# Convolution stage of a three-stage kernel: the next group's transposes and low parts ahead of the row numbers, exponentials ahead of the reads

## The diff under test

On TensorE the rank sums of group i-2 move from ahead of the transposes of group i-1 to behind them and behind the second convolution part. On VectorE the low parts of group i-1 go ahead of the row numbers of group i-2. On ScalarE the exponentials of group i-1 go ahead of the four reads of group i. No instruction is added, dropped or resized.

```diff
 # TensorE
                         conv(i, b, k, 0)
-                        if not static or i >= 2:
-                            ranks(i - 2, b, (k - 2) % GB)
                         if not static or i >= 1:
                             transpose(i - 1, b, (k - 1) % GB, 0)
                             transpose(i - 1, b, (k - 1) % GB, 1)
                         conv(i, b, k, 1)
+                        if not static or i >= 2:
+                            ranks(i - 2, b, (k - 2) % GB)
                         if not static or i >= 1:
                             logits(i - 1, b, (k - 1) % GB)
                         conv(i, b, k, 2)
                         conv(i, b, k, 3)
                     steps(pe, step)
-                    ranks(NG - 2, B - 1, GB - 2)
                     transpose(NG - 1, B - 1, GB - 1, 0)
                     transpose(NG - 1, B - 1, GB - 1, 1)
+                    ranks(NG - 2, B - 1, GB - 2)
 # ScalarE
                             hi_xt(i - 1, b, (k - 1) % GB, 0)
                             hi_xt(i - 1, b, (k - 1) % GB, 1)
+                            exps(i - 1, b, (k - 1) % GB)
                         for v in range(4):
                             read_conv(i, b, k, v)
-                        if not static or i >= 1:
-                            exps(i - 1, b, (k - 1) % GB)
                         metas(i, b, k)
 # VectorE
+                        if not static or i >= 1:
+                            lo_xt(i - 1, b, (k - 1) % GB, 0)
+                            lo_xt(i - 1, b, (k - 1) % GB, 1)
                         if not static or i >= 2:
                             dest(i - 2, b, (k - 2) % GB)
                         if not static or i >= 1:
-                            lo_xt(i - 1, b, (k - 1) % GB, 0)
-                            lo_xt(i - 1, b, (k - 1) % GB, 1)
                             route(i - 1, b, (k - 1) % GB)
                     steps(dve, step)
-                    dest(NG - 2, B - 1, GB - 2)
                     lo_xt(NG - 1, B - 1, GB - 1, 0)
                     lo_xt(NG - 1, B - 1, GB - 1, 1)
+                    dest(NG - 2, B - 1, GB - 2)
```

## The computation

```python
# convolution: 7 taps per head, 8 heads of 24 columns, 4 x 3584 tokens of 192 columns
out = np.einsum('hk,bskhg->bshg', softmax(weight), windows(x))   # rows x
# first mixture of experts: rows with x @ w_skip > 0 go to expert argmax(x @ w_gate)
gate = softmax(x @ w_gate)[argmax]; x += gate * (relu(x @ w1[e]) @ w2[e])
# second mixture: every row, expert argmax(x @ w_gate2 + bias[modality])
out = gate2 * (relu(x @ w1b[e]) @ w2b[e])
```

## Where the time went without the edit

| | before |
|---|---|
| time, median of 3 (lowest to highest) | 1303.53 us (1299.57 to 1308.49) |
| the profiled execution's own time | 1305.56 us |
| its span | 1303.8 us |
| granted TensorE clock, mean | 0.903 |
| TensorE busy | 1161.6 us (89%) |
| VectorE busy | 635.7 us (49%) |
| GpSimd busy | 462.0 us (35%) |
| ScalarE busy | 450.8 us (35%) |

### One profiled run, no edit

The page is one execution under the profiler, slowest core; times in us unless marked ns, Lnnn a source line. Parts: engine busy times, 40 slices in busy tenths (PEclk is TensorE's granted clock), DMA queues, the critical chain, the costliest instruction groups (busy, mean ns, idle before and its releaser), DMA issues. The chain is left out here.

```text
span 1303.8 us, 27275 instructions
## 1 busy us (share of the span) xinstructions
PE 1161.6 (89%) x8549; PEld 1135.0 (87%) x8550; DVE 635.7 (49%) x1896; ACT 450.8 (35%) x847; POOL 462.0 (35%) x576
## 2 busy tenths in 40 slices
PE   6778776639999999999994699999999999999997
PEld 5777666638999999999894699999999999999997
DVE  2545454443566656666666344434444443444444
ACT  2322222213434344444342433333333333333333
POOL 3544444542323233333232333232332323233234
PEclk8766676656999999999997899999999999999999
DMA  5333333244253342441412421111111111111111
GB/s 141 90 98 103 89 91 89 74 141 121 70 135 106 81 114 57 135 119 53 133 55 77 116 73 40 40 42 39 43 37 44 40 40 40 41 43 37 44 40 29
DMA packets 85580, 97.91 MB, mean 75 GB/s; under 512 B 26738, under 2 KB 76230, under 8 KB 85554
## 3 DMA queue, kind: packets, MB, share of 16 engines
q1 hardware_dynamic: 68362, 67.04, 19.9%
q0 software_dynamic: 15072, 28.47, 6.5%
q10 hardware_dynamic: 2120, 2.09, 0.5%
HBM read 65.79 MB, written 33.54 MB: 76 GB/s over the span
## 5 line engine op out<-in xcount | busy, mean ns | idle before, releaser
L884 PE MATMUL p_h<-xt,w_up 128*128 128x256 f32 x3600 | 461.8, 285 | 15.7 <-ACT xt L956 9.5
L884 PEld LDWEIGHTS p_h<-xt,w_up 128*128 128x128 f32 x3600 | 449.3, 191 | 20.7 <-ACT xt L956 11.7
L897 PE MATMUL p_y<-w_dn,hid_hi 128*128 128x384 f32 (+1 forms) x1440 | 446.7, 371 | 1.1 <-DVE hid_lo L1075 1.1
L977 ACT ACTIVATE hid_hi<-p_h 128x512 fp32r<-128x512 f32 x360 | 214.2, 598 | 516.0 <-PE p_h L884 476.5
L1075 DVE SCALAR_TENSOR_TENSOR hid_lo<-p_h,hid_hi 128x512 fp32r<-128x512 f32 x360 | 246.8, 691 | 219.6 <-ACT hid_hi L977 183.5
L893 PE MATMUL p_y<-w_dn,hid_lo 128*128 128x192 f32 (+1 forms) x1440 | 352.2, 255 | 0.0
L893 PEld LDWEIGHTS p_y<-w_dn,hid_lo 128*128 128x128 f32 x1440 | 275.7, 192 | 0.0
L897 PEld LDWEIGHTS p_y<-w_dn,hid_hi 128*128 128x128 f32 x1440 | 272.1, 189 | 2.1 <-DVE hid_lo L1075 1.2
L831 POOL DMA_INDIRECT out<-y_out,idx x114 | 112.3, 985 | 239.8 <-DVE y_out L1068 219.4
L824 POOL TENSOR_TENSOR split<-ahead,split 128x256 fp32r<-128x256 f32 x94 | 64.3, 684 | 313.2 <-ACT split L960 313.2
L430 POOL DMA_INDIRECT buckets<-rows,idx x128 | 122.2, 955 | 116.6 <-DVE idx L691 77.7
(11 more groups left out here) (190 smaller groups left out, 1225.0 us busy)
## 6 DMA issues: line engine op xcount, KB each, us to landing
ahead<-buckets SPq DMA_DIRECT2D x94, 202.0 KB
x_in<-in_x SPq DMA_DIRECT2D x16, 672.0 KB
stage<-in_w SPq DMA_DIRECT2D x11, 768.0 KB
kept<-buckets SPq DMA_DIRECT2D x33, 202.0 KB, 2.4
stage<-in_w SPq DMA_DIRECT2D x11, 512.0 KB
stage<-in_w SPq DMA_DIRECT2D x22, 256.0 KB
x_in<-in_w_t SPq DMA_DIRECT2D x9, 512.0 KB, 7.2
x_in<-in_w_t SPq DMA_DIRECT2D x9, 256.0 KB, 8.4
```

The source lines that it names most:

```text
L884: mm = nc.tensor.matmul(o, w_up[:, slot, w, f * P:(f + 1) * P], xt[:, a * UNIT:(a + 1) * UNIT], start=(m == 0), stop=(m == len(terms) - 1))
L897: mm = nc.tensor.matmul(p_y[:, t, 0:2 * COLS], hid_hi[:, f, c], w_dn[:, slot, f, :, 0:COLS], start=(f == 0), stop=(f == FT - 1))
L977: nc.scalar.activation(hid_hi[:, 2 * b:2 * b + 2, :], p_h[:, b % HB, :].rearrange("p (f c) -> p f c", f=2), ACT.Relu).then_inc(hi_done, 1)
```

## Timing with the edit

The kernel now needs 1.2% more time.

| | before | changed |
|---|---|---|
| time, median (lowest to highest) of 10 runs each | 1303.39 us (1296.62 to 1308.49) | 1318.73 us (1311.3 to 1325.4) |
| ratio, 95% interval | | 1.0124 (1.0097 to 1.0151) |
| the profiled execution's own time and its span | 1305.56 us, 1303.8 us | 1328.29 us, 1326.6 us |
| start of the first expert matmul in the profile | 292.21 us | 316.45 us |

The kernel is slower by 15.3 us. The profiled execution of the changed kernel took 9.6 us more than the median, so its stage, which ends 24.2 us later, overstates the loss; a second profile is in the experiments.

What follows compares the result with a forecast made beforehand. No engine was full; a chain from ScalarE's third read through row numbers to the scatter held the convolution loop. About 0.7 us more a group, some 10 us in all, gave 1312 us, range 1252 to 1352.

Steps and rivals of the forecast that it cites:

- The first half of the reason: In the convolution loop, row numbers wait for transposes and all four low parts; scatters start about 4.3 us later.
- the likeliest case: Convolution loop: ScalarE's unnamed wait stays as long, a group needs about 0.7 us more, some 10 us in all: 1312.
- the unnamed wait: ScalarE's wait before the third convolution read, 83.4 us over the stage, with a releaser the trace cannot name.
- the prediction's second case: ScalarE's wait before the read hangs on the scatters' end: up to 3.7 us a group on top, near 1350 us.
- The other side: Logits and reads fall into GpSimd's idle time, loop about 12 us, near 1250 us; faster by over 1%: chance 0.37.

## Review

### Why the prediction was right, and where its sum was not

The prediction was slower by 0.6%, 1312 us, within 1252 to 1352. The kernel took 1318.73 us, 1.24% slower. The side and the range held, but the range was 100 us wide and faster by over 1% had a chance of 0.37 against 0.41 for slower, so that alone says little. The first half of the reason held: the row numbers now wait for the transposes and the low parts. The sum of the likeliest case did not.

The main cause: a step of the loop is the time from a group's first scatter to the moment at which TensorE's late results are told to ScalarE (the release), some 11.5 us, plus the path from there to the next scatter, and the change made that path longer. Before, the fourth read of the convolution was told at 11.50 us, and the exponentials, their sums and the row numbers followed, 4.11 us. In the changed kernel the reads are over by then in nearly all steps (3.5 to 7.5 us after the first scatter in the step shown), but in most steps both halves of the transposes are told together at 10.5 to 11.6 us, and both copies, both low parts and the row numbers follow: 5.58 us. That is 1.5 us more a step at the same release; over two profiles the mean step grew from 15.69 to 16.54 and 17.22 us, 11 and 20 us in 13 steps, around the 15.3 measured. Within the second of these profiles the steps with both halves told together took 16.11 to 16.94 us, and four in which the first half was copied earlier 15.60 to 15.66, no more than before.

The TensorE clock is not the cause: from 40 to 260 us the granted clock averaged 0.66 before, and 0.63 and 0.69 in the two profiles of the changed kernel; the one at 0.69 still took 14.1 us more from the first scatter to the first expert matmul.

- That the unnamed wait of ScalarE's reads hangs on the end of the scatters was the prediction's second case, and it is what the runs show, though of the fourth read and not of the third, on which it hung the row numbers: before, with the third read as early as 7.16 us after the first scatter, the fourth came at 11.46, and the same 4.1 us followed. With two more scatters a group, 2.5 us of issue, the kernel before took 34.3 us more and the changed kernel 43.4, although GpSimd had been idle for 5.9 and 7.4 us a step. In the changed kernel the copies moved from 11.53 to 14.26 us.
- That case put up to 3.7 us a step on top of the likeliest case's 0.7; the whole step grew by 0.9 to 1.5. Over 13 steps 3.7 us on top of 1312 us would be 1360 and not 1350, which is 3.7 us on top of the time before. In the step shown the reads were over at 7.5 us and the transposes at 10.9, before the release at 11.5, so only the copies, the low parts and the row numbers came behind it.
- The likeliest case put 2.3 us of VectorE and ScalarE into the loop, because the reads stand behind the exponentials, and netted 0.7 us, without saying how. In the changed kernel that chain does not set the usual step: the last read starts at 7.0 us, 4.5 us before the copies. With the exponentials alone ahead of the reads the kernel took 1297.80 us against 1302.33, ratio 0.9963 (0.9913 to 1.0012): no loss. Single steps there were held by that chain, up to 19.3 us, and others were shorter, down to 13.5; their mean was 15.5.
- What the exponentials did is indirect. With TensorE's and VectorE's orders alone the kernel was faster, 1294.31 us, ratio 0.9939 (0.9903 to 0.9975), with steps of nearly the length before, so most of its gain lies elsewhere and is not explained. There the transposes start 4.5 us after the first scatter, the first half is copied before the release, and only 4.29 us follow it. With the exponentials in front, reads and transposes come some 3.5 us later, the first half meets the release as well, and 1.3 us is added to every such step. So neither part costs time alone; the two together do.
- With the exponentials moved behind the second read of the changed kernel, the first half was mostly copied early again, a usual step took 15.8 us, and the kernel took 1304.34 us against 1304.24 for the kernel before, ratio 1.0019 (0.9981 to 1.0058).
- The other side, near 1250 us, had logits and reads fall into GpSimd's idle time, the unnamed wait go and the loop shrink to 12 us. Logits and reads mostly did come out of the late telling, but the telling did not go: it passed on to the transposes.

Why TensorE's results are told late is not settled. The trace's end of a matmul is modelled, so it cannot tell a late end from a late message. The Trainium skill says the same (Perfetto Trace Analysis, section "Tensor Engine Instruction (MATMUL, LD_WEIGHTS)": the end time is estimated, and the semaphore's way to the other engines lies outside the profiled window); this case agrees with a copy that starts 5.36 us after the modelled end of the transposes it waits for.

### What to carry to other kernels

Where a loop waits on a releaser that the trace cannot name, measure that wait from the start of each other engine's work, step by step: a fixed distance (here 11.5 us from the first scatter) points to what the loop hangs on, and lengthening that work (here by two scatters) tests it. Then count only the path from the release to the next start, and ask of each new order what is still undone at that moment. Two moves that each cost nothing can cost together, when one brings work behind the release that the other had brought out in front of it.

### What the runs showed of the hardware that was not expected

While GpSimd issued indirect DMAs (eight of 112 rows each, 1.25 us apart), waits for TensorE's results ended late, 1.8 to 5.4 us after the modelled end of the matmuls in two steps followed matmul by matmul. In these and the steps with two more scatters the last of them ended 1.8 to 2.1 us after the last issue's end; in others it was as little as 0.6 us. Some ended while scatters were still being issued: with TensorE's and VectorE's orders alone, a first half of the transposes was copied 8.68 us after the first scatter, 3.3 us after its modelled end. TensorE itself went on with its next matmuls. In the early part of a scatter the waits still ended in time: in the changed kernel the fourth read started 7.00 us after the first scatter, close behind its convolution. Whether the issuing, the transfers or their completion messages do this was not tried.
